# Packed attention and two MoE layers: four sections of small tiles a batch in place of seven

### What does this kernel compute?

```python
p_packed = sm_attn(p, k, v)              # softmax(p k^T / 8) v, per batch and head
out = sm_attn(q, p_packed, p_packed)     # softmax(q p_packed^T / 8) p_packed
x = out.transpose(0, 2, 1, 3).reshape(4608, 512)
h = x @ w_in                             # 512 -> 2048, first MoE
x = (h - np.tanh(h)) @ w_out             # 2048 -> 512
h = x @ w_in2                            # second MoE
y = (s * np.maximum(h, 0) ** 2 + b) @ w_out2
```

### Which lines change?

The M rounds go to odd pairs, one pair earlier (`round_of`), and second scores (q = 1 and q = 3, one half each) or packed rows (q = 7) stand right behind the round in the same section, `side_tiles`, which waits there until all of the pair's g is formed. Second scores use banks 6 and 7 in place of 4 and 5. The transposes of packed rows go to the next pair, q = 0; those of the first attention's probabilities go from q = 5 to q = 6. First scores of a batch come in two pieces (448 and 128 columns) in place of three. ScalarE's and VectorE's programs are reordered to match: the move of P1 waits for the banks' readers, one output copy (`copy_o(b - 1, 0)`) stands ahead of the round's copies at q = 1, and VectorE's part of a round is cut in two with `turn2` between. The diff, with little context:

```diff
         return slice(t * U1, (t + 1) * U1), slice(0, U1)
-    lo, hi = (0, P, P + BANK - U1, S)[t:t + 2]
+    if b == 2:
+        lo, hi = (0, P, P + BANK - U1, S)[t:t + 2]
+    else:
+        lo, hi = (0, BANK - D, S)[t:t + 2]
     at0 = D if t == 0 else U1
...
 def s1_pieces(b):
-    return 2 if b < 2 else 3
+    return 3 if b == 2 else 2
...
     return max(0, s1_before(b) - 2)
+def round_of(p):
+    if p == PLAIN:
+        return 3
+    return (p + 3) // 2 if p > PLAIN and p % 2 == 1 and (p + 3) // 2 < ROUNDS else None
...
     def s1_bank(b, n, t):
-        return 2 * n + t if b == 0 else 6 * t + n if b == 1 else n + (6 if (b, t) == (2, 2) else SIDE)
+        return 2 * n + t if b == 0 else 6 * t + n if b == 1 else n + (6 if b > 2 or t == 2 else SIDE)
     def s2_bank(w):
-        return 2 if w == 1 else 6 if w == 3 else SIDE
+        return 2 if w == 1 else 6 if w >= 3 else SIDE
     def t1_banks(n):
...
     def pk_bank(n):
-        return SIDE + n % 2
+        return (SIDE if n < 4 else 6) + n % 2
     def pt_bank(n):
...
                 for t in range(2):
-                    sp.wait_ge(s1_done, s1_before(b) - (b > 2) * (1 - t))
+                    sp.wait_ge(s1_done, s1_before(b))
                     sp.dma_start(K[:, :, t * U1:(t + 1) * U1], rows[:, :, t * U1:(t + 1) * U1]
...
                 pe.wait_ge(ppc_ready, 2 * b + 2)
-                if 1 <= b < B - 1:
+                if b == 1 or u == 0 and b < B - 1 and b > 1:
                     scores1(b + 1, 1 + u)
...
                 pe.wait_ge(p5_copied, p - PLAIN + 1)
-                if q % 2 == 0 and p // 2 + 1 < ROUNDS:
-                    m_block(p // 2 + 1)
-                if q == 1 and b + 1 < B:
-                    scores2(2 * b + 2)
-                if q == 5 and b + 2 < B:
+                if p == PLAIN:
+                    m_block(round_of(p))
+                if q == 0 and 1 <= b < B - 1:
+                    packed_t(2 * b + 2)
+                    packed_t(2 * b + 3)
+                if q == 6 and b + 2 < B:
                     transpose1(2 * b + 4)
+            def side_tiles(p):
+                b, q = divmod(p, PF)
+                if q % 2 == 0:
+                    return
+                if round_of(p):
+                    m_block(round_of(p))
+                if q in (1, 3) and 1 <= b < B - 1:
+                    pe.wait_ge(g_done, 4 * p + 4)
+                    scores2(2 * b + 2 + q // 2)
                 if q == 7 and b + 2 < B:
+                    pe.wait_ge(g_done, 4 * p + 4)
                     if b + 3 < B:
...
                 b, q = divmod(p, PF)
-                if q == 1 and b + 1 < B:
-                    pe.wait_ge(turn2_done, 2 * b + 2)
-                    if b + 2 < B:
-                        pe.wait_ge(s1_out, s1_copied(b + 2) + 2)
-                    scores2(2 * b + 3)
-                if q == 5 and b + 2 < B:
+                if q == 6 and b + 2 < B:
                     pe.wait_ge(tcopy_done, 2 * b + 4)
                     transpose1(2 * b + 5)
-                if q == 7 and b + 2 < B:
-                    if b + 3 < B:
-                        pe.wait_ge(s1_out, s1_copied(b + 3) + 1)
-                    packed_t(2 * b + 4)
-                    packed_t(2 * b + 5)
             def side_free(p, bank):
...
                     pe.wait_ge(s1_out, s1_copied(2) + 2)
-                elif q % 2 == 0 and p // 2 + 1 < ROUNDS:
-                    pe.wait_ge(mb_ready, 4 * (p // 2 - 1) + 1 + bank - C11)
-                elif q == 1 and b + 1 < B:
-                    pe.wait_ge(turn2_done, 2 * b + 3)
-                    if b + 2 < B:
-                        pe.wait_ge(s1_out, s1_copied(b + 3))
-                elif q == 5 and b + 2 < B:
+                elif round_of(p):
+                    pe.wait_ge(mb_ready, 4 * (round_of(p) - 2) + 1 + bank - C11)
+                elif q == 0 and 1 <= b < B - 1:
+                    pe.wait_ge(ppc_ready, 2 * b + 4)
+                elif q == 6 and b + 2 < B:
                     pe.wait_ge(tcopy_done, 2 * b + 5)
-                elif q == 7 and b + 2 < B:
-                    pe.wait_ge(ppc_ready, 2 * b + 6)
...
                 side(p)
+                side_tiles(p)
                 second_d(a + 1, 0)
...
                 wait(act, add_done, 2 * k)
+                b, q = divmod(p - 1, PF)
+                if q in (1, 3) and 1 <= b < B - 1:
+                    act.wait_ge(turn2_done, 2 * b + 2 + q // 2)
+                    if q == 1 and b + 2 < B:
+                        act.wait_ge(s1_out, s1_copied(b + 2) + 2)
+                if q == 7 and b + 2 < B:
+                    act.wait_ge(pn_done, 2 * b + 6)
+                    if b + 3 < B:
+                        act.wait_ge(s1_out, s1_copied(b + 3) + 1)
                 nc.scalar.copy(banks[:, U2B, 0:U1], banks[:, C11, 0:U1]).then_inc(p1_moved, 1)
...
                     at_high_part(1, 0)
-                if q % 2 == 1 and (p - 1) // 2 + 1 < ROUNDS and p > PLAIN:
-                    m_sums((p - 1) // 2 + 1, 0)
+                if round_of(p - 1):
+                    m_sums(round_of(p - 1), 0)
                 tanh_pair(p, 1)
                 tanh_pair(p, 2)
-                if q % 2 == 1 and (p - 1) // 2 + 1 < ROUNDS and p > PLAIN:
-                    m_sums((p - 1) // 2 + 1, 1)
+                if round_of(p - 1):
+                    m_sums(round_of(p - 1), 1)
                 tanh_pair(p, 3)
-                if q % 2 == 0 and p // 2 + 1 < ROUNDS:
-                    m_round(p // 2 + 1)
+                if b >= 1 and q == 1:
+                    copy_o(b - 1, 0)
+                if round_of(p):
+                    m_round(round_of(p))
                 if q % 2 == 0 and 2 * p - 1 < FC:
...
                         copy_s1(b + 2, 1)
-                    copy_o(b - 1, 0)
                     copy_o(b - 1, 1)
-                    if b + 2 < B:
-                        copy_s1(b + 2, 2)
                     copy_o(b - 1, 2)
                     copy_o(b - 1, 3)
-                if b + 2 < B and q == 5:
+                if b == 0 and q == 5:
+                    exp2(3)
+                if b + 2 < B and q == 6:
                     copy_t1(nxt + 2)
-                    if b == 0:
-                        exp2(3)
                     copy_t1(nxt + 3)
...
                     at_high_part(b + 1, 2)
-                if b + 2 < B and q == 7:
-                    place_packed(nxt + 2)
-                    place_packed(nxt + 3)
+                if 1 <= b < B - 1 and q == 0:
+                    place_packed(nxt)
+                    place_packed(nxt + 1)
                 if b == 0 and q == 7:
...
                 last.then_inc(ppc_ready, 1)
-            def m_round(k):
-                n = k - 2
-                dve.wait_ge(m_done, k + 1)
+            def m_views(k):
                 a1, a2 = (banks[:, m_banks(k) + g, :].rearrange("p (a x f) -> p a x f", a=2, x=2) for g in range(2))
                 slots = slice(2 * k % 4, 2 * k % 4 + 2)
-                raw = lambda j: MB_RAW[:, slots, j, 1, :]
+                return a1, a2, slots, lambda j: MB_RAW[:, slots, j, 1, :]
+            def m_round_first(k):
+                n = k - 2
+                a1, a2, slots, raw = m_views(k)
+                dve.wait_ge(m_done, k + 1)
                 dve.wait_ge(a21_copied, n + 1)
...
                                         ).then_inc(mb_ready, 1)
+            def m_round_last(k):
+                n = k - 2
+                a1, a2, slots, raw = m_views(k)
                 dve.wait_ge(m_high, 2 * n + 2)
...
             low_g1(3)
-            m_round(2)
+            m_round_first(2)
+            m_round_last(2)
             at_mix(0)
...
                     if q == 2:
-                        max2_(nxt)
                         sub2(nxt)
                     if q == 3 and b + 2 < B:
-                        max1(nxt + 2)
                         max1(nxt + 3)
...
                     minus_pair(p, i)
-                if b >= 1 and b + 1 < B and q == 1:
-                    turn2(nxt)
+                if round_of(p - 1):
+                    m_sums(round_of(p - 1), 0)
+                    m_sums(round_of(p - 1), 1)
                 if b == 0 and q == 5:
                     sum2_(2)
-                if q % 2 == 0 and p // 2 + 1 < ROUNDS:
-                    m_round(p // 2 + 1)
-                if q % 2 == 1 and (p - 1) // 2 + 1 < ROUNDS and p > PLAIN:
-                    m_sums((p - 1) // 2 + 1, 0)
-                    m_sums((p - 1) // 2 + 1, 1)
+                if round_of(p):
+                    m_round_first(round_of(p))
+                if 1 <= b < B - 1 and q in (1, 3):
+                    turn2(nxt + q // 2)
+                if round_of(p):
+                    m_round_last(round_of(p))
                 if b >= 1 and b + 1 < B:
-                    if q == 1:
-                        turn2(nxt + 1)
-                    if q == 3:
-                        max2_(nxt + 1)
+                    if q in (1, 3):
```

(5 more changed lines are left out.)

### Where does the old version spend its time?

One profiled execution on the slowest core, in us unless ns is written; L12 is line 12 of the kernel. 1 busy time (PEld: TensorE's weight loads), 2 busy tenths in 40 slices (PEclk: granted clock), 3 DMA queues, 4 the chain that ended last, 5 costly groups with the idle time before them and its releaser, 6 DMA issues.

```text
span 1383.6 us, 23247 instructions
## 1 busy us (share of the span) xinstructions
PE 1372.9 (99%) x8232; PEld 1123.6 (81%) x8232; DVE 1007.5 (73%) x1782; ACT 727.8 (53%) x1463; POOL 162.7 (12%) x212
## 2 busy tenths in 40 slices
PE   8999999999999999999999999999999999999999
PEld 6777877778787878788899888888888888888887
DVE  7888878787887879776567557855598457845665
ACT  4776666666666665665322334743365334733354
POOL 1123332223332233000000000000000000000000
PEclk9999999999999999999999999999999999999999
DMA  9879889898889876859789757675577557665355
GB/s 367 278 273 313 272 255 283 271 279 277 258 269 259 277 227 225 284 160 336 261 299 345 268 190 251 220 235 188 194 272 234 194 203 267 204 224 198 101 188 195
DMA packets 133457, 342.30 MB, mean 247 GB/s; under 512 B 27104, under 2 KB 63072, under 8 KB 123360
## 3 DMA queue, kind: packets, MB, share of 16 engines
q1 hardware_dynamic: 133200, 340.24, 74.8%
q10 hardware_dynamic: 144, 0.59, 0.1%
HBM read 277.87 MB, written 62.91 MB: 246 GB/s over the span
## 4 chain that ended last, share of the span: by engine, by line
PE 95%; DVE 2%; DMA 1%; ACT 0%; issue 0%; SPq 0%; DVEq 0%; ACTq 0%
PE banks L375 12%; PE banks L376 11%; PE banks L377 11%; PE banks L1035 7%; PE banks L1070 7%; PE banks L1068 7%; PE banks L1034 7%; PE banks L1036 7%; PE banks L1069 7%; PE banks L1142 4%; PE banks L1144 4%; PE banks L1143 4%; PE banks L873 2%; PE banks L854 1%; PE banks L830 1%; DMA w_out_ring<-w_out_parts_scratch 1%
## 5 line engine op out<-in xcount | busy, mean ns | idle before, releaser
L375 PE MATMUL banks<-g_high,w_out_ring 128*128 128x512 f32 x640 | 259.1, 405 | 0.7 <-DMA w_out_ring<-w_out_parts_scratch 0.7
L376 PE MATMUL banks<-g_low,w_out_ring 128*128 128x512 f32 x640 | 251.6, 393 | 0.0
L377 PE MATMUL banks<-g_high,w_out_ring 128*128 128x512 f32 x640 | 249.8, 390 | 0.0
L1034 PE MATMUL banks<-x_operands_wide,w_in_first 128*128 128x512 f32 x448 | 174.3, 389 | 0.0
L1035 PE MATMUL banks<-x_operands_wide,w_in_first 128*128 128x512 f32 x448 | 174.3, 389 | 0.0
L1036 PE MATMUL banks<-x_operands_wide,w_in_first 128*128 128x512 f32 x448 | 174.3, 389 | 0.0
L1068 PE MATMUL banks<-g_high,w_out_ring 128*128 128x512 f32 x448 | 174.3, 389 | 0.0
L1069 PE MATMUL banks<-g_low,w_out_ring 128*128 128x512 f32 x448 | 174.3, 389 | 0.0
L1070 PE MATMUL banks<-g_high,w_out_ring 128*128 128x512 f32 x448 | 174.3, 389 | 0.0
L375 PEld LDWEIGHTS banks<-g_high,w_out_ring 128*128 128x128 f32 x640 | 120.0, 188 | 48.6 <-issue 31.9
L377 PEld LDWEIGHTS banks<-g_high,w_out_ring 128*128 128x128 f32 x640 | 120.3, 188 | 27.5
(11 more groups left out here) (260 smaller groups left out, 2703.9 us busy)
## 6 DMA issues: line engine op xcount, KB each, us to landing
w_out_ring<-w_out_parts_scratch SPq DMA_DIRECT2D x128, 512.0 KB, 5.1
w_out_ring<-w_out_operands_scratch SPq DMA_DIRECT2D x128, 512.0 KB, 3.7
w_in_ring<-w_in SPq DMA_DIRECT2D x32, 1024.0 KB, 7.9
w_in_first<-w_in_operands_scratch SPq DMA_DIRECT2D x30, 1024.0 KB, 5.0
w_in_first<-w_in_operands_scratch SPq DMA_DIRECT2D x30, 768.0 KB, 4.2
qT<-q_T SPq DMA_DIRECT2D x16, 576.0 KB, 8.1
x1T_scratch<-out_store SPq DMA_DIRECT2D x9, 1024.0 KB, 7.5
v_rows<-v_rows SPq DMA_DIRECT2D x8, 1024.0 KB, 8.0
```

The source lines that it names most:

```text
L375: nc.tensor.matmul(out, high, rhigh, start=first, stop=False)
L376: nc.tensor.matmul(out, high, rlow, start=False, stop=False)
L377: return nc.tensor.matmul(out, low, rhigh, start=False, stop=last)
L1034: nc.tensor.matmul(out, high, xh, start=j in (0, 3) and kp == 0, stop=False, skip_group_check=True)
```

### How fast was the old version?

| | before |
|---|---|
| time, median of 3 runs | 1386.28 us (1385.71 to 1387.74) |
| profiled execution: time, span | 1385.45 us, 1383.6 us |
| TensorE busy | 1372.9 us, 99% of the span |
| VectorE busy | 1007.5 us, 73% |
| ScalarE busy | 727.8 us, 53% |
| DMA engines, mean busy share | 0.75 (main queue 74.8%) |
| TensorE, share of the chain that ended last | 95% |
| granted TensorE clock | 1.00 in every stretch |

### What did the forecast say?

TensorE was taken to set the time; savings of 5.4 and 3.6 us against losses of 3.6 and 6 to 7 us came within 2 us of nothing: 1386.5 us, 8 times in 10 between 1380.0 and 1391.0.

### Faster or slower?

Change in run time: +1.0%.

| | before | after |
|---|---|---|
| time, median of 6 runs each | 1385.99 us (1385.38 to 1388.73) | 1399.49 us (1398.57 to 1405.25) |
| ratio, 95% interval | | 1.0102 (1.0082 to 1.0123) |
| profiled execution: time, span | 1385.45, 1383.6 us | 1403.24, 1400.6 us |
| TensorE busy | 1372.9 us, 99% | 1374.9 us, 98% |
| ScalarE, VectorE busy | 727.8, 1007.5 us | 721.1, 1011.6 us |

The account below looks back on a forecast made before the run.

Parts of the forecast that it names:

- TensorE sets the time: Whole kernel: TensorE is busy for 99% of the span at full clock.
- the time at stake lies in the sections: First MoE: the few microseconds at stake lie in each batch's seven interruptions, where 64x32-tile products break the 128x128 stream.
- The saving of 0.3 us for each of 18 sections: First MoE, six batches: three sections fewer in each, about 0.3 us a section, 5.4 us saved.
- the old waits of 3.6 us: Pair after the scores and around late second scores: waits of about 0.6 us a batch go, 3.6 us saved.
- the products behind a round start 0.2 us late: Behind rounds: scores or packed rows wait for all four parts of g, 18 x 0.2 = 3.6 us lost.
- The late move of P1: Pair q = 1: ScalarE's queue makes the next pair's move about 1 us late, six or seven times, 6 to 7 us lost.
- the wait for all of g as 0.2 us everywhere: Small products behind a round: last subtraction ended 1.01 us after the round began, so they start some 0.2 us late, 18 times.
- The other side that the forecast named: ScalarE's queue at q = 1 is shorter and the move comes in time, giving 1380.5 us; faster by over 0.2%: 0.32.

### Why was the prediction wrong?

The forecast was no change, 1386.5 us, between 1380 and 1391; measured were 1399.5 us, 13.5 us more than before. The main cause of the slowdown is the order of ScalarE's program at q = 1: one output copy, put ahead of the round's three copies, waits for a bank that is filled late, and everything that the next pair needs stands in the queue behind it. With these two items exchanged and nothing else, the kernel took 1386.9 us in place of 1399.5 us.

The Trainium skill says of ScalarE and VectorE that they take their instructions in strict order (Perfetto Trace Analysis, the section on the Tensor Engine instruction). The trace agrees: in batch 3 of the kernel after, the round that these copies read had ended at 276.21 us, ScalarE was idle, and they began at 278.54 us, behind the output copy that is written ahead of them.

An account of batches 1 to 6 in one trace of each kernel, from successive starts of TensorE's rows: each start's distance to the next, less 0.1315 us for a 288-column and 0.2325 us for a 512-column product, goes to the column of the place where it stands; transposes and rounding of starts are left out, so a line adds up to a few us less than the whole.

| us in batches 1 to 6 | whole | section entries | exits | small products, with waits inside | waits and restarts before a pair's products |
|---|---|---|---|---|---|
| before | 463.5 | 4.3 | 5.6 | 43.8 | 4.2 |
| after | 475.1 | 2.2 | 4.2 | 46.1 | 16.8 |
| after, the round's copies put ahead of the output copy | 459.3 | 2.1 | 3.9 | 44.5 | 3.5 |

Point by point:

- That TensorE sets the time was right; it was idle more, not busier. That the time at stake lies in the sections was not: most of the loss stands before the products of the pair that follows (16.8 us against 4.2 us).
- The saving of 0.3 us for each of 18 sections, 5.4 us, was too large. Entries and exits fell by 3.5 us in all (9.9 to 6.4), about 0.2 us a section; in these batches there are 24 sections in place of 41, so 17 fewer.
- That the old waits of 3.6 us would go was wrong: with the round's copies ahead of the output copy, waits and restarts are 3.5 us against 4.2 us before, a gain of 0.7 us.
- That the products behind a round start 0.2 us late, 3.6 us in all, was about right as a bound: they started 1.06 us behind it in most sections, where 0.9 us would do, and the small products with the waits inside took 2.3 us more. In two sections at q = 3 the wait was 0.85 to 0.94 us, for the reason in the last part; with the round's copies ahead of the output copy the small products of these two started 1.14 and 1.12 us behind the round, and all small products took 0.7 us more than before.
- The late move of P1, put at about 1 us a batch and 6 to 7 us in all, had the right place and the right queue, and the wrong size. This is the step that failed most. The pair at q = 1, measured from one of ScalarE's U2 moves (one a pair, the copy from bank U2B to U3B) to the next, took, in batch 2, 12.57 us after and 10.57 us with the round's copies ahead of the output copy; the difference was 1.7 to 2.1 us in each of batches 1 to 5 (9.8 us in all), and 0.4 us in each of batches 6 and 7, so 10.7 us; the whole kernel gained 12.6 us. Left out of the forecast was that the delay is passed on: VectorE's part of the round and `turn2` start late, so P1 itself waits (0.29 us), ScalarE waits once more for `turn2` (1.18 us) before the score columns, and the wait then costs 1.51 us and 0.2 us of restart.
- Not seen at all was batch 0. The prediction took the wait for all of g as 0.2 us everywhere, from a pair in which VectorE subtracts at once. In b = 0, q = 7, VectorE's program has a transposition and four subtractions for the next probabilities ahead of the last three subtractions of g; the wait was 2.37 us, and at the low clock behind it (0.60 and 0.54) the packed products took 2.3 us in place of 1.25 us. With the subtractions of g put first there, on top of ScalarE's order, the kernel took 1383.4 us in place of 1386.9 us; that is 2.2 us under the kernel before (1385.5 us in the same runs), which is what the four sections bring with these two orders mended.

In the forecast's own terms, with the first three taken from the kernel that has the round's copies ahead of the output copy, so that nothing counts twice: 3.9 us saved at the edges (5.4 us forecast), 0.7 us of old waits gone (3.6 us), 0.7 us of later starts (3.6 us), 12.6 us for ScalarE's order and the late move (6 to 7 us), and 3.5 us for batch 0 (nothing). That adds up to some 12 us against the 13.5 us measured; the first three are of single traces, the last two of medians, so it closes only roughly. The other side that the forecast named, 1380.5 us with the late move gone, is by its own terms about 1381 us; with that move and batch 0 both mended the kernel took 1383.4 us.

The rest of the 12.6 us that ScalarE's order gave, some 2 us beyond the 10.7 us counted, is not traced to single rows. The trace after has a stretch at low clock that the trace with the round's copies ahead of the output copy has not: 440 to 450 us, granted clock 0.83, starts with one of the five waits of 1.5 us, and the pair behind it took 9.79 us in place of 8.31 us there; the four others left the clock at full, as did all five in the kernel with VectorE's order alone changed. The kernel after varied over 6.7 us from run to run, and such stretches may be why; this was not tested.

### What carries over to other kernels?

When sections are merged on the engine that sets the time, follow the programs of the engines that empty their banks item by item, and look for an item whose input comes only after the section: it holds up all that stands behind it. Put the work that is ready ahead of it. A new wait for "all of" something costs what the slowest pair makes of it, not what the usual pair shows, so look at first and last batches, where the programs differ.

### What did the runs show of the hardware?

A wait of TensorE costs more than its length if the clock falls with it. The granted clock fell to 0.60 and 0.54, near the lower of its two levels (1.2 of 2.4 GHz), behind an idle time of 2.37 us in the kernel after, and to 0.50 and 0.71 behind one of 2.45 us in the kernel with ScalarE's order alone changed. It was 1.00 in the same section where the idle time was gone. After a wait of 1.5 us it fell once and stayed at 1.00 nine times, in two traces.

VectorE's subtractions with both inputs in SBUF stretched beside GpSimd's operations. Two of them took 0.83 us at 274.10, and 2.04 us at 295.57, where GpSimd ran an operation of two inputs; the one behind them, with an input in PSUM (`banks`), kept 0.45 us (after, timelines of VectorE and of GpSimd, 294-299 us):

```profile
295.57 2.04 DVE L2093 TENSOR_TENSOR g_ring<-sums,tanh 128x288 f32<-128x288 f32 x2
297.54 0.45 DVE L2093 TENSOR_TENSOR g_ring<-banks,tanh 128x288 f32<-128x288 f32 x1
```

```profile
295.82 1.48 POOL L807 TENSOR_TENSOR w_out_blocks<-w_out_blocks_raw,w_out_blocks 128x512 fp32r<-128x512 f32 x1
297.26 1.62 POOL L807 TENSOR_TENSOR w_out_s_s<-w_out_s_s_raw,w_out_s_s 128x256 fp32r<-128x256 f32 x2
```

In the whole trace, 84 of these subtractions with both inputs in SBUF had no GpSimd operation beside them and took 0.44 to 0.46 us each. The 120 with one input in PSUM took 0.44 to 0.46 us whether GpSimd was at work (31 of them) or not. At 295.57 the stretch made the last subtraction late by 1.2 us, and the section, which now waits for it, idled 0.94 us. The Trainium skill says that a Vector instruction with two SBUF inputs reads the second through an interface shared with GpSimd (VectorE: DVE Perf Modes, the section on two Vector instructions with no wait between them); these rows agree with it.
